# A long FFT convolution whose spectrum stays in SBUF, computed by halves of its frequencies with x as the stationary operand

### What does this kernel compute?

```python
def _attn_ref(x, h):                     # B, S, D = 4, 5696, 128
    L = 2 * S
    Xf = np.fft.rfft(x, n=L, axis=1)
    Hf = np.fft.rfft(h, n=L, axis=0)
    Yf = Xf * Hf[None, :, :]
    return np.fft.irfft(Yf, n=L, axis=1)[:, :S, :]

def reference(**kw):
    x = _attn_ref(x, h).reshape(B * S, D)
    x = _moe_ref(x, ...)      # top-1 experts with a capacity, dim 128, hidden 1024
    return _moe2_ref(x, ...)  # top-1 experts with a gate weight
```

### What was edited?

The scratch `spec_a` is gone. An SBUF tile `spec` holds the spectrum of 45 of the 90 frequencies; stages one and two are run for the first 45, and then again for the other 45. In stage one x is now the stationary operand: for each of the five sequences (four of x, and h) and each of 64 values of d, a 89 x 128 slice of x (64 values of n2 for d and for d + 64) is loaded, and the transform matrix of the half, 90 columns (45 real, 45 imaginary), moves. Eight such matmuls make a group, evicted by two copies on VectorE and two on ScalarE, each 64 partitions x 360 elements. Each half loads all of x and h from DRAM, one sequence at a time into one of two buffers, in runs of 64 floats (256 bytes). Stage two reads `spec` in place, and loads only its matrix. Its work buffers lie in the second x buffer, so that in the second half the load of sequence 1 waits for the end of the first half's stage two. The loops over k and over groups are written out instead of being hardware loops. Stage three reads 90 rows rather than 96.

```diff
-        a_d = scratch("spec_a", [K1, 2, R2, SEQH])
+KH = K1 // 2
+PU = 4
+NGR = (B + 1) * (D // 2) // (2 * PU)
+PERB = NGR // (B + 1)
+XW = R2 * D
+            spec = cv("spec", [P, KH, SEQH])
+            xin = [cv(f"xin{i}", [P, XW]) for i in range(2)]
+            fwd1 = cv("fwd1", [P, 2, K1])
+            zout = [cv(f"zout{i}", [P, SEQ]) for i in range(2)]
+        carve = carve_of(xin[1], at)
+        m_in = [carve(MID) for _ in range(NB2)]
+        hsp = [carve(2, D) for _ in range(2)]
+        xri = [carve(SEQ) for _ in range(2)]
+        prod = [carve(2, SEQ) for _ in range(2)]
...
+        def group_of(w, r, g):
+            both = group_bank(w)[R2 * g:R2 * (g + 1), :].rearrange("p (h c) -> p h c", h=2)[:, :, 0:PU * 2 * KH]
+            return both.rearrange("p h (u r k) -> p r k h u", u=PU, r=2)[:, r, :, :, :]
+
+        def spec_of(w, r, g):
+            s0 = w // PERB * D + g * (D // 2) + w % PERB * 2 * PU
+            return spec[R2 * r:R2 * (r + 1), :, s0:s0 + 2 * PU].rearrange("p k (h u) -> p k h u", h=2)
+
+        def group_bank(w):
+            return wide[(2, 0, 1, 3)[w % 4]]
...
@@ SyncE
+            xv = x.rearrange("b (n m) (g d) -> b n m g d", m=R2, g=2)
+            hv = h.rearrange("(n m) (g d) -> n m g d", m=R2, g=2)
+            def load_x(b):
+                for g in range(2):
+                    half = xin[b % 2][:, XW // 2 * g:XW // 2 * (g + 1)].rearrange("p (m d) -> p m d", m=R2)
+                    for r0, r1 in split(N1):
+                        src = xv[b, r0:r1, :, g, :] if b < B else hv[r0:r1, :, g, :]
+                        sp.dma_start(half[r0:r1], src).then_inc(x_ld[b % 2], 16)
...
+            load_x(0)
+            load_x(1)
+            for hf in range(2):
+                if hf:
+                    sp.wait_ge(s2_z, KH)
+                    load_x(1)
+                for b in range(2, B + 1):
+                    sp.wait_ge(s1_pe, NGR * hf + PERB * (b - 1))
+                    load_x(b)
+                sp.wait_ge(s1_pe, NGR * hf + PERB * B)
+                for k in range(KH * hf, KH * hf + NB2):
+                    load_m(k)
+                if hf == 0:
+                    sp.wait_ge(s1_pe, NGR)
+                    load_x(0)
+                for k in range(KH * hf, KH * hf + KH):
+                    if k % KH + NB2 < KH:
+                        load_m(k + NB2)
+                    store_z(k)
@@ TensorE
+            def stage1(hf, w):
+                b, d0 = w // PERB, w % PERB * 2 * PU
+                if w % PERB == 0:
+                    pe.wait_ge(x_ld[b % 2], 64 * (hf * (3 if b % 2 == 0 else 2) + b // 2 + 1))
+                if w >= 4:
+                    pe.wait_ge(s1_act, NGR * hf + w - 3)
+                    pe.wait_ge(s1_dve, NGR * hf + w - 3)
+                elif hf and w == 3:
+                    pe.wait_ge(s2_zc, KH)
+                xs = xin[b % 2][0:N1, :].rearrange("p (c d) -> p d c", d=D // 2)
+                for u in range(2 * PU):
+                    o = u // PU * 512 + u % PU * 2 * KH
+                    last = mm(group_bank(w)[:, o:o + 2 * KH], xs[:, d0 + u, :], fwd1[0:N1, :, KH * hf:KH * (hf + 1)],
+                              start=True, stop=True)
+                last.then_inc(s1_pe, 1)
...
-                    hs = a_in[u][:, SEQ:SEQH]
+                hs = spec[:, k % KH, SEQ:SEQH]
...
-                    mm(bank[q][:, :], m_in[u][:, R2:R2 + P], a_in[u][:, 0:SEQ], start=True, stop=True).then_inc(s2_x, 1)
+                mm(bank[q][:, :], m_[:, R2:R2 + P], spec[:, k % KH, 0:SEQ], start=True, stop=True).then_inc(s2_x, 1)
@@ ScalarE and VectorE
+            def stage1(hf, w):
+                act.wait_ge(s1_pe, NGR * hf + w + 1)
+                for r in range(2):
+                    last = copy(spec_of(w, r, 1), group_of(w, r, 1))
+                last.then_inc(s1_act, 1)
...
+            def stage1(hf, w):
+                dve.wait_ge(s1_pe, NGR * hf + w + 1)
+                for r in range(2):
+                    last = v.tensor_copy(spec_of(w, r, 0), group_of(w, r, 0))
+                last.then_inc(s1_dve, 1)
```

More of the change, by code:

```diff
@@ L65 @@
 ARENA = 2 * N1 + 2 * 2 * G * SEQ + NB2 * (SEQH + MID) + 2 * (2 * D + 2 * SEQ + SEQ + SEQ)
+XW = R2 * D
+WORK2 = NB2 * MID + 2 * (2 * D + SEQ + 2 * SEQ)
+assert WORK2 <= XW
 FC = F // P
@@ L238, in build, with cv, carve_of, carve @@
         ys_d = scratch("sorted2", [E * REGION + T3, ROW])
-        bank = [ctx.enter_context(nc.psum_tensor(f"bank{i}", [P, 512], F32)) for i in range(8)]
-        arena = sb("arena", [P, ARENA])
-        at = [0]
[L247 to L263, removed]
+        wide = [ctx.enter_context(nc.psum_tensor(f"wide{i}", [P, 1024], F32)) for i in range(4)]
+        bank = [wide[i // 2][:, i % 2 * 512:(i % 2 + 1) * 512] for i in range(8)]
+        tabs = sb("tabs", [P, TABW])
+        wg1 = sb("wg1", [P, E])
+        idg = sb("idg", [P, D + E])
+        with ExitStack() as conv:
+            def cv(name, shape):
+                return conv.enter_context(nc.sbuf_tensor(name, shape, F32))
+            spec = cv("spec", [P, KH, SEQH])
+            xin = [cv(f"xin{i}", [P, XW]) for i in range(2)]
+            fwd1 = cv("fwd1", [P, 2, K1])
+            zout = [cv(f"zout{i}", [P, SEQ]) for i in range(2)]
+        def carve_of(base, at):
+            def carve(*dims):
+                n = int(np.prod(dims))
+                v = base[:, at[0]:at[0] + n]
+                at[0] += n
+                if len(dims) == 1:
+                    return v
+                names = "abcd"[:len(dims)]
+                return v.rearrange(f"p ({' '.join(names)}) -> p {' '.join(names)}",
+                                   **{k: d for k, d in zip(names, dims)})
+            return carve
+        at = [0]
+        carve = carve_of(xin[1], at)
         m_in = [carve(MID) for _ in range(NB2)]
@@ L267, in build @@
         prod = [carve(2, SEQ) for _ in range(2)]
-        zout = [carve(SEQ) for _ in range(2)]
-        assert at[0] <= ARENA
-        at[0] = 0
+        assert at[0] <= XW
+        arena = sb("arena", [P, ARENA])
+        at = [0]
+        carve = carve_of(arena, at)
         inv1 = carve(2, N1)
         zin = [carve(2, G, SEQ) for _ in range(2)]
-        assert at[0] <= stage1_end
         yout = [carve(B, G * D) for _ in range(2)]
@@ L290, in build @@
         assert at[0] <= ARENA
-        tabs = sb("tabs", [P, TABW])
         def tab(name, p=P):
@@ L380, in build @@
         s_f1 = sem("s_f1")
-        s_xpad = sem("s_xpad")
-        s_zpad = sem("s_zpad")
         x_ld = [sem(f"x_ld{i}") for i in range(2)]
-        s1_re = sem("s1_re")
-        s1_im = sem("s1_im")
-        s1_h = sem("s1_h")
+        s1_pe = sem("s1_pe")
         s1_act = sem("s1_act")
         s1_dve = sem("s1_dve")
-        a_st = [sem(f"a_st{i}") for i in range(2)]
-        a_ld = [sem(f"a_ld{i}") for i in range(NB2)]
+        m_ld = [sem(f"m_ld{i}") for i in range(NB2)]
         s2_h = sem("s2_h")
@@ L505, in _, with store_z, load_m @@
             sp.dma_start(fwd1[0:KP, :, :], fwd1_d[:, :, :]).then_inc(s_f1, 16)
[L508 to L524, removed]
+            xv = x.rearrange("b (n m) (g d) -> b n m g d", m=R2, g=2)
[6 more added lines that the diff above has]
+                        sp.dma_start(half[r0:r1], src).then_inc(x_ld[b % 2], 16)
+            bvk = b_d.rearrange("k r n s -> k (r n) s")
+            def store_z(k):
+                sp.wait_ge(s2_zc, k + 1)
+                sp.dma_start(bvk[k:k + 1].rearrange("k p s -> (k p) s"), zout[k % 2][:, :]).then_inc(z_st[k % 2], 16)
+            def load_m(k):
+                if k % KH >= NB2:
+                    sp.wait_ge(s2_z, k - NB2 + 1)
+                sp.dma_start(m_in[k % NB2][:, :], mid_d[k:k + 1].rearrange("k p s -> (k p) s")).then_inc(m_ld[k % NB2], 16)
+            load_x(0)
+            load_x(1)
             sp.dma_start(tabs[:, :], tables_d[:, :]).then_inc(s_const, 16)
@@ L701, in inverse2 @@
+            def inverse2(k):
                 pe.wait_ge(s2_p, k + 1)
-                if upto(k, 2):
+                if k >= 2:
                     pe.wait_ge(s2_zc, k - 1)
[L704 to L716, removed]
-                    hs = a_in[u][:, SEQ:SEQH]
[L718 to L721, removed]
-                    mm(bank[q][:, :], m_in[u][:, R2:R2 + P], a_in[u][:, 0:SEQ], start=True, stop=True).then_inc(s2_x, 1)
-                    if upto(k, 2):
-                        inverse2(k - 2, (u - 2) % NB2)
@@ L727, in _, with stage2 @@
[L727 to L731, removed]
+                q = k % 2
+                mm(bank[6 + q][:, :], m_in[k % NB2][:, 4 * R2:6 * R2], prod[q][:, 0, :], start=True, stop=True).then_inc(s2_z, 1)
+            def stage2(k):
+                hf, q, m_ = k // KH, k % 2, m_in[k % NB2]
+                pe.wait_ge(m_ld[k % NB2], 16 * (k // NB2 + 1))
+                if k % KH == 0:
+                    pe.wait_ge(s1_act, NGR * (hf + 1))
+                    pe.wait_ge(s1_dve, NGR * (hf + 1))
+                if k >= 2:
```

(152 more changed lines are left out.)

3 lines of the change are left out of this document (removed).

### What did one profiled run look like?

The page is one execution under the profiler, slowest core; times in us unless marked ns, Lnnn a source line. Parts: engine busy times, 40 slices in busy tenths (PEclk is TensorE's granted clock), DMA queues, the critical chain, the costliest instruction groups (busy, mean ns, idle before and its releaser), DMA issues.

```text
span 2290.9 us, 34896 instructions
## 1 busy us (share of the span) xinstructions
PE 1936.9 (85%) x10057; PEld 1488.4 (65%) x10057; DVE 1265.7 (55%) x4025; ACT 951.3 (42%) x2046; POOL 719.0 (31%) x618
## 2 busy tenths in 40 slices
PE   7786999699823889797979787977779999999998
PEld 3343444355511767575757566755679999999998
DVE  2223777522367676666666666411346666666665
ACT  2333887522121333333333333433335555555554
POOL 0001000000043435444444353545414344444434
PEclk9988999899955999998989999989989999999999
DMA  6777999877685011111011101101178888888885
GB/s 187 249 233 223 312 312 313 240 193 206 179 316 186 20 38 30 43 30 42 27 42 30 40 29 42 51 28 35 36 266 280 281 279 283 279 281 282 279 283 170
DMA packets 161012, 382.26 MB, mean 167 GB/s; under 512 B 29813, under 2 KB 88876, under 8 KB 135581
## 3 DMA queue, kind: packets, MB, share of 16 engines
q1 hardware_dynamic: 120749, 287.59, 39.3%
q10 hardware_dynamic: 11696, 57.94, 7.4%
q0 software_dynamic: 28480, 35.66, 5.3%
HBM read 273.07 MB, written 109.13 MB: 167 GB/s over the span
## 4 chain that ended last, share of the span: by engine, by line
PE 55%; issue 16%; POOL 9%; DMA 9%; DVE 6%; SPq 3%; ACT 1%; another core or an unknown queue 1%; ACTq 0%; POOLq 0%; DVEq 0%
PE bank L951 8%; PE bank L952 8%; PE bank L953 8%; POOL sorted L1659 5%; PE bank L864 5%; DMA arena<-in_dft_mid_dram 4%; POOL xr L1650 4%; PE bank L767 3%; PE bank L768 2%; DMA arena<-in_h_dram 2%; PE bank L688 2%; PE bank L788 2%; PE bank L689 2%; PE bank L885 2%; PE bank L750 2%
## 5 line engine op out<-in xcount | busy, mean ns | idle before, releaser
L1154 ACT ACTIVATE arena<-bank 128x356 f32<-128x356 f32 x512 | 239.0, 469 | 525.7 <-PE bank L887 399.1
L1553 DVE SCALAR_TENSOR_TENSOR hlo<-bank,hhi 128x374 fp32r<-128x374 f32 x544 | 297.7, 548 | 191.1 <-ACT hhi L1187 130.6
L864 PE MATMUL bank<-arena 128*128 128x356 f32 x1024 | 401.3, 475 | 0.0
L1187 ACT ACTIVATE hhi<-bank 128x374 fp32r<-128x374 f32 x544 | 263.3, 484 | 250.7 <-PE bank L953 208.5
L1687 POOL DMA_INDIRECT out_dram<-orow,slot x204 | 247.3, 1212 | 380.7 <-DVE slot L1592 321.8
L1650 POOL DMA_INDIRECT xr<-conv_y,idx x192 | 213.9, 1114 | 197.9 <-PE bank L828 132.4
L885 PE MATMUL bank<-xhi,wsp 128*128 128x356 f32 x512 | 257.2, 502 | 15.5 <-ACT arena L1154 10.0
L1659 POOL DMA_INDIRECT sorted<-arena,slot x192 | 193.8, 1009 | 147.9 <-DVE slot L1332 82.6
L951 PE MATMUL bank<-xhi,wsp 128*128 128x374 f32 x544 | 193.2, 355 | 3.0 <-DMA wsp<-w_split 3.0
L1631 POOL TENSOR_TENSOR wsp<-arena,wsp 128x1024 fp32r<-128x1024 f32 x16 | 40.9, 2556 | 463.2 <-ACT wsp L1104 463.2
L864 PEld LDWEIGHTS bank<-arena 128*128 128x128 f32 x1024 | 185.6, 194 | 0.7
(11 more groups left out here) (216 smaller groups left out, 3693.9 us busy)
## 6 DMA issues: line engine op xcount, KB each, us to landing
wsp<-w_split SPq DMA_DIRECT2D x136, 1024.0 KB, 5.4
arena<-spec_a SPq DMA_DIRECT2D x90, 320.0 KB, 3.4
spec_a<-arena ACTq DMA_DIRECT2D x16, 1600.0 KB
spec_b<-arena SPq DMA_DIRECT2D x90, 256.0 KB, 3.5
arena<-spec_b SPq DMA_DIRECT2D x16, 1280.0 KB
arena<-in_dft_mid_dram SPq DMA_DIRECT2D x90, 192.0 KB, 4.3
arena<-in_moe_w_dram SPq DMA_DIRECT2D x32, 512.0 KB, 6.2
w_split<-wsp ACTq DMA_DIRECT2D x16, 1024.0 KB, 5.3
```

Of the source, the lines that this page charges most:

```text
L864: r = mm(bank[Z1[t % 2]][:, 0:T1], w2raw[u][:, f * D:(f + 1) * D], h32[:, f, :], start=(f == 0), stop=(f == FC - 1))
L1154: nc.scalar.activation(h32[:, f, :], bank[H1[q % len(H1)]][:, 0:T1], ACT.Relu).then_inc(m_hh[0], 1)
L1187: nc.scalar.activation(hh[:, f, 0:T], bank[f % 4][:, 0:T], ACT.Relu).then_inc(m_hh[m_], 1)
L1553: v.scalar_tensor_tensor(hl[:, f, 0:T], bank[f % 4][:, 0:T], 0.0, hh.bitcast(F32)[:, f, 0:T], ALU.max, ALU.subtract).then_inc(m_hl[m_], 1)
```

### How fast was the old version?

| What | Value |
|---|---|
| Time, median of 3 | 2304.42 us (2304.09 to 2306.78) |
| Profiled execution, its own time | 2292.69 us |
| Its span in the trace | 2290.9 us |
| First matmul of stage one (L688) | 10.76 us |
| First matmul of stage two (L720) | 206.85 us |
| First matmul of stage three (L767) | 451.42 us |
| TensorE, VectorE, ScalarE busy, share of span | 85%, 55%, 42% |
| DMA traffic in the span | 382.26 MB, 167 GB/s |

### Faster or slower?

Change in run time: +10.4%.

The changed kernel takes 2537.02 us (median of 10, 2531.75 to 2545.78), the kernel before 2300.37 us beside it: a ratio of 1.104 (95% interval 1.101 to 1.106), so 237 us slower. It lies far above the range of the prediction.

What follows compares the result with a forecast made beforehand. The prediction took DMA to pace stage two before, and loads to decide stage one after. Stage two saves about 29 us, stage one (189 us) gains nothing; 29 + 3, about 32 us less, gives 2272 us, range 2230 to 2360.

Steps and rivals of the forecast that it cites:

- stage one at 189 us: Stage one, both halves: nine exposed loads 153 us, two unhidden computations 26 us, starts and slower clock some 10 us; no gain.
- 0.1 us for a small float32 matmul: Stage one: steady estimate per instruction, from four of 128 columns in 0.64 us; 1.6 us a group of 16.
- 130 us of 1,280 such instructions: Stage one's TensorE work if fed: 80 groups of 16 instructions, 13 us a sequence; the loads decide.
- a slow weight load: Stage one: weights of x, 128 columns 256 bytes apart, might load slowly, a loss in small; no size given.
- a 256-byte piece at 22 ns: Load of x: 768 pieces on the fullest engine, 17 us a sequence, within 12 to 22 us (16 to 28 ns).
- slower pieces as the strongest way to a loss: Load of x: pieces at some 40 ns, 31 us a sequence, 126 us more, near 2398 us; slower overall 0.36.
- the whole gain that was forecast: Whole kernel: 29 us from stage two plus 3, about 32 us less, 2272 us; chance of faster 0.59.
- 2.3 us a frequency and 217 us in all: Stage two without spectrum slices: 207 us for 90 frequencies plus 5 us start and drain per half, against 246 us before.

### Why was the prediction wrong?

**The main cause of the 237 us is the low clock of stage three, brought by a detail of the diff that the prediction never priced.** Before, the two 512-column matmuls of stage three read 96 rows, six of them zeros; the change makes it 90. Both kernels enter the stage at 1.2 GHz (granted clock 0.50), behind a wait of some 14 us. With 96 rows the clock was back at 1.00 after 5 us; with 90 rows TensorE stayed at 0.50 through the whole stage, back to back, and the stage took 333 us instead of 173. With 96 rows put back in the changed kernel, alone, the clock was 1.00 and the kernel came down from 237 to 82 us above the one before. With 90 rows put into the kernel before, alone, that kernel grew by 158 us (one run). The rest of the convolution around it did not matter for this. Why 90 rows keep the clock low stays open.

The Trainium skill (TensorE: Matmul & The Clock Gate, "What's actually happening") says that a monitor sets the clock by how busy TensorE has been. Here TensorE shows as 100% busy in both cases and only the one with 96 rows has the high clock; by the profile's busy share alone the two cannot be told apart.

**The second cause is the cost of an instruction in stage one.** Stage one grew from 192 to 307 us; stage two gave back 31 us, and some 82 us of loss are left. The prediction put stage one at 189 us. It took 0.1 us for a small float32 matmul with its 128-column weight load, estimated from stage two of the kernel before, and made 130 us of 1,280 such instructions, most of it hidden behind the loads. Measured were 0.218 us and 140 + 139 us of TensorE back to back (640 instructions in each half), so that the loads hardly counted. Two effects lie on top of each other:

- Each column of the weights lies 256 bytes from the next. At the high clock an instruction took 0.209 us so, and 0.110 us with adjacent floats. The prediction named a slow weight load as a loss "in small"; it nearly doubled the term. The Trainium skill (SBUF — State Buffer, "Door 1: The DMA port swizzle") says that SBUF has 16-byte lines and each access that crosses to a new one pays. The runs agree in direction at the high clock, 0.209 against 0.110 us; at the low one the layouts hardly differ, 0.218 against 0.214 us.
- The clock did not hold. With spread weights it fell to 0.50 within some 9 us of back-to-back work with no wait. With adjacent weights it held until a 10.6 us wait for a load, and with 90 columns it did not come back (0.214 us an instruction for the last 512). With adjacent weights, 96 rows and 128 columns it came back after each wait (one run).

Removing one of the two alone bought little. All of these have 96 rows in stage three. With the stride kept, 96 rows, 128 rows, or 96 rows and 128 columns in stage one left the kernel 85 to 92 us above the one before; with adjacent weights and 90 columns it was 64 us (89 rows) and 78 us (96 rows, and about 8 us of clearing ahead of the first load), one run each. Adjacent weights, 96 rows and 128 columns together gave +6 us (one run), with that clearing still in it; its stage three began 5 us later than in the kernel before, where the changed kernel's began 82 us later. Whether 89 rows would do there was not tried, nor was a layout that gives adjacent weights and the right result.

**The load of x was priced near, and was not what decided.** The prediction put a 256-byte piece at 22 ns on the fullest engine, 17 us a sequence, and named slower pieces as the strongest way to a loss. The changed kernel's queue takes 16.1 us to issue a sequence's four transfers; over the 768 pieces of the fullest engine that is 21 ns each, an estimate from the queue and not from the landing. The working behind 22 ns was weaker than its result: it divided the software queue's time by 68,352 rows, 28 ns each, while the queue's row counts 28,480 packets, 68 ns each of 1.25 KB. By packets the same line gives 23 ns for 256 bytes.

Where the loads did set the pace, in the run with adjacent weights, 96 rows and 128 columns, the sequences of the first stage one started 20.5 us apart. There a load begins when its buffer is free, at 49.3 us, and the matmuls on it begin at 72.2 us, 23 us later. Over nine loads the 3.5 us more than forecast make 32 us (an estimate), as much as the whole gain that was forecast. So with both causes removed the kernel came out at +6 us, and not 32 us ahead.

**Stage two came out as forecast in its sum, by two errors that cancel.** It was put at 2.3 us a frequency and 217 us in all without the slices of the spectrum. It takes 2.15 to 2.16 us in steady state, and its two halves lasted 111 us (165.0 to 275.8) and 104 us (417.5 to 521.0), 215 us. The first half has a stall that the prediction did not foresee: the load of x for the second half holds SyncE's queue (5.78 and 8.21 us for two transfers of many pieces), the matrices of stage two are issued behind it, and TensorE waits 7.35 us for one and then runs some matmuls at the low clock.

**The steps that failed.** First, stage three had no term in the sum: the lines of the diff with 90 instead of 96 rows were in view and got no price, and the stage took 161 us more. Second, the term of 0.1 us an instruction in stage one was mis-sized: it was 0.218 us, by stride and clock, and stage one took 307 us where 189 were forecast. The danger that the prediction put first, slow pieces in the load, lay where the traffic was and did not come.

### What carries over to other kernels?

When a diff changes the rows, the columns or the stride of matmuls, price the clock of each stage as well as its work, and look for a pad that it drops. Here six rows of zeros were worth 154 to 158 us, since the stage that lacked them never left 1.2 GHz after the wait ahead of it. Take the price of a small matmul only from a row whose weights lie as they will lie; and when a low clock hides another limit, remove both in one experiment, as each alone may show nothing. Where an experiment changes the data, read the start of the next stage and not only the time of the kernel.

### What did the runs show of the hardware?

- Granted clock 0.50 for 333 us of back-to-back float32 matmuls of 90 rows x 512 columns (each instruction 1.06 us by the median) among shorter ones. The same stream with 96 rows also began at 0.50, and ran at 1.00 from 5 us on (0.59 to 0.64 us).
- A weight load of 89 x 128 floats with its 90-column matmul, per instruction (a float32 matmul has two): 0.110 us with adjacent floats and 0.209 us with floats 256 bytes apart, both at the high clock; 0.214 and 0.218 us at the low one.
- Loads in 256-byte pieces held the issuing queue for 16.1 us per 2.9 MB, about 21 ns for each of 768 pieces of the fullest engine, and what was issued behind them came late.
- The profile shows a clock of 1.00 up to the first change on record, whatever the clock is; the duration of a known matmul (1.91 us against 1.02 us for a pair of 512 columns here) tells the level.
